# First-stage stores on GpSimd's queue, a new order at layer changes, and side products moved ahead

### What is the reference?

```python
X = np.fft.rfft(x, axis=1)                      # x: 2 batches x 3008 tokens x 256, float32
F = (filt_r + 1j * filt_i)[None, :, :]
y = np.fft.irfft(X * F, n=3008, axis=1).reshape(6016, 256)
gate = 1.0 / (1.0 + np.exp(-(y @ w_gate)))      # 256 -> 1536
z = gate * (y @ w_val) @ w_out                  # 1536 -> 256
h = z @ w_in                                    # 256 -> 2048
return (h * (1.0 / (1.0 + np.exp(-1.702 * h)))) @ w_out2    # 2048 -> 256
```

### Which lines change?

The stores of batch 1's stage A leave SyncE's queue for GpSimd's, in quarters: the last quarter, which lies under `ring1`, after the sums of the first two weights, the others one in each of the first three steps. SyncE's stores of the first two weights stand ahead of its wait for `c_stored`. The last feed of a phase goes through its blocks in the order D, C, A, B, ScalarE copies the finished accumulators at an earlier place in its order (`empty_acc`), and VectorE splits block D ahead of block B's gating in layer 2. The side job stands two products earlier in a gate step (kind "G") and in a layer 2 step (kind "U"); ScalarE's part of it (`leave_job`) moves too.

```diff
--- before.py
+++ after.py
@@ -109,6 +109,8 @@
 
 def feed_order(q):
 
+    if last_feed(q):
+        return BLOCK_D, BLOCK_C, BLOCK_A, BLOCK_B
     return (BLOCK_D, BLOCK_A, BLOCK_C, BLOCK_B) if first_feed(q) else (BLOCK_A, BLOCK_D, BLOCK_C, BLOCK_B)
 
 
@@ -517,6 +519,7 @@
         down_high, down_ready = sem("down_high"), sem("down_ready")
         x_raw, x_sums, x_high, x_ready = sem("x_raw"), sem("x_sums"), sem("x_high"), sem("x_ready")
         y_sums, y_high, y_ready = sem("y_sums"), sem("y_high"), sem("y_ready")
+        a1_late_stored = sem("a1_late_stored")
         p1_done, u1_done, u2_done = sem("p1_done"), sem("u1_done"), sem("u2_done")
         out_a, out_c, out_b = sem("out_a"), sem("out_c"), sem("out_b")
         forked, p5_done, p5_kept = sem("forked"), sem("p5_done"), sem("p5_kept")
@@ -679,14 +682,10 @@
             store_c_rest()
             for q in range(1, DOWN_RING - 1):
                 load_down(q)
-            sp.wait_ge(a_evac, A_CHUNKS + GAP1)
-            store_a1(0, 2 * GAP1)
-            sp.wait_ge(late_evac, GAP2)
-            store_a1(2 * GAP1, NH)
+            for n in range(2):
+                store_up(n)
             sp.wait_ge(c_stored, 64)
             load_d(2)
-            for n in range(2):
-                store_up(n)
 
             def load_b_bg(j):
 
@@ -726,7 +725,8 @@
                 if phase[0] == 2 and g == 2 and x_target(phase) is not None:
                     load_d(2 * x_target(phase) + 1)
                 if phase == (1, 0) and g == 10:
-                    sp.wait_ge(a1_stored, 64)
+                    sp.wait_ge(a1_stored, 96)
+                    sp.wait_ge(a1_late_stored, 32)
                     sp.wait_ge(x_ready, 14)
                     for j in (BC_CHUNKS, BC_CHUNKS + 1):
                         load_b_bg(j)
@@ -795,11 +795,24 @@
                     pool.dma_start(out.rearrange("(k p) n -> p k n", p=P)[:, :, tile_columns(2 * p + t)],
                                    o_sb[:, 2 * t:2 * t + 2, 0:pair_width(p)]).then_inc(out_stored, 16)
 
+            def store_a1(part):
+
+                i0 = part * NH // 4
+                for h in range(2):
+                    pool.dma_start(a_dram[1, :, h * NH + i0:h * NH + i0 + NH // 4, :],
+                                   x_fg[h * SLOTS:(h + 1) * SLOTS, i0:i0 + NH // 4, 0, :]
+                                   ).then_inc(a1_late_stored if part == 3 else a1_stored, 16)
+
             for n in range(2):
                 sums_of_w(n)
+            pool.wait_ge(a_evac, A_CHUNKS + GAP1)
+            pool.wait_ge(late_evac, GAP2)
+            store_a1(3)
             for n, (phase, g) in enumerate(STEPS):
                 if (m := up_build_place(phase, g)) is not None:
                     sums_of_w(m)
+                if phase == (1, 0) and g < 3:
+                    store_a1(g)
                 if g == 3 - phase[0] and n >= SETS[1] and PHASES[PHASES.index(phase) - 1][0] == 1:
                     sums_of_y(PHASES[PHASES.index(phase) - 1][1])
                 if g == 2 and n >= SETS[1] and PHASES[PHASES.index(phase) - 1][0] == 2:
@@ -890,7 +903,8 @@
                 w = pair_width(p)
                 if i == ORDER[0]:
                     if p == 1:
-                        act.wait_ge(a1_stored, 64)
+                        act.wait_ge(a1_stored, 96)
+                        act.wait_ge(a1_late_stored, 32)
                     else:
                         act.wait_ge(out_b, last_step((1, p - 1)) + 1)
                 act.wait_ge(x_raw, 4 * (p - 1) + (2 if i < 2 else 4))
@@ -998,14 +1012,16 @@
                 layer, p = phase
                 before = PHASES[PHASES.index(phase) - 1] if n >= SETS[1] else None
                 fork(n)
+                if before and g == 3 - layer:
+                    empty_acc(before, 0)
                 keep_p5(n)
                 if n == 0:
                     for i in FIRST_ORDER[3:]:
                         high_of_first(i)
                 if n and kind(n - 1) != "G":
                     high_of_gated(n - 1, BLOCK_B)
-                if before and g == 3 - layer:
-                    empty_acc(before, 0)
+                if before and layer == 1 and g == 1:
+                    empty_acc(before, 1)
                 if (m := up_build_place(phase, g)) is not None:
                     high_of_w(m)
                 if (q := down_build_place(phase, g)) is not None:
@@ -1022,26 +1038,24 @@
                     high_of_prod(j)
                 if kind(n) == "G":
                     score(n, BLOCK_A)
+                    leave_job(phase, g)
                     score(n, BLOCK_D)
                     score(n, BLOCK_C)
-                    leave_job(phase, g)
                     score(n, BLOCK_B)
                 if kind(n) == "V":
                     high_of_gated(n, BLOCK_A)
-                    if before and g == 1:
-                        empty_acc(before, 1)
                     high_of_gated(n, BLOCK_D)
                     leave_job(phase, g)
                     high_of_gated(n, BLOCK_C)
                 if kind(n) == "U":
                     score(n, BLOCK_A)
+                    if before and g == 0:
+                        empty_acc(before, 1)
+                    leave_job(phase, g)
                     high_of_gated(n, BLOCK_A)
                     score(n, BLOCK_D)
                     score(n, BLOCK_C)
                     high_of_gated(n, BLOCK_D)
-                    leave_job(phase, g)
-                    if before and g == 0:
-                        empty_acc(before, 1)
                     score(n, BLOCK_B)
                     high_of_gated(n, BLOCK_C)
             high_of_gated(len(STEPS) - 1, BLOCK_B)
@@ -1206,6 +1220,7 @@
             low_of_first(5)
             low_of_first(1)
             for n, (phase, g) in enumerate(STEPS):
+                layer = phase[0]
                 if (j := c_place(phase, g)) is not None:
                     direct(j)
                     cross(j)
@@ -1238,8 +1253,11 @@
                     low_of_gated(n, BLOCK_A)
                     gated(n, BLOCK_D)
                     gated(n, BLOCK_C)
+                    if layer == 2:
+                        low_of_gated(n, BLOCK_D)
                     gated(n, BLOCK_B)
-                    low_of_gated(n, BLOCK_D)
+                    if layer == 1:
+                        low_of_gated(n, BLOCK_D)
                     low_of_gated(n, BLOCK_C)
                     low_of_gated(n, BLOCK_B)
                 if n == 0:
@@ -1422,11 +1440,11 @@
                     down(n, 2)
                     product(n, 2)
                     down(n, 3)
+                    job(n)
                     product(n, 7)
                     down(n, 4)
                     product(n, 3)
                     down(n, 5)
-                    job(n)
                     product(n, 4)
                     down(n, 6)
                     down(n, 7)
@@ -1437,10 +1455,13 @@
                     product(n, 6)
                     product(n, 2)
                     down(n, 1)
+                    if kind(n) == "G":
+                        job(n)
                     product(n, 7)
                     product(n, 3)
                     down(n, 2)
-                    job(n)
+                    if kind(n) == "V":
+                        job(n)
                     product(n, 4)
                     down(n, 3)
             q = len(FED) - 1
```

### Where does the old version spend its time?

How to read it: one execution, slowest core, us unless ns; L and a number is a source line. 1 busy time by engine, 2 the same in 40 slices (tenths; PEclk the granted TensorE clock), 3 DMA queues, 4 the chain that set the end, 5 groups by cost and what they waited for, 6 DMA issues and landing times.

```text
span 1203.6 us, 15207 instructions
## 1 busy us (share of the span) xinstructions
PE 1147.7 (95%) x5026; PEld 914.7 (76%) x5026; DVE 735.2 (61%) x1151; ACT 681.9 (57%) x1205; POOL 132.5 (11%) x150
## 2 busy tenths in 40 slices
PE   8875989999999999999999999999999999999998
PEld 2343877777788788788888788888788888788787
DVE  0553566776777677567655566555567555567564
ACT  4643465566666656555655556555556555556554
POOL 0431240102322000012000012000101000100000
PEclk9898999999999999999999999999999999999999
DMA  9978456555556665534455434555343454343530
GB/s 375 359 224 292 166 202 238 197 181 166 193 187 220 236 220 194 181 116 145 145 191 178 161 120 145 175 186 178 127 145 119 175 189 158 133 142 141 180 114 33
DMA packets 66265, 217.50 MB, mean 181 GB/s; under 512 B 6204, under 2 KB 28092, under 8 KB 65080
## 3 DMA queue, kind: packets, MB, share of 16 engines
q1 hardware_dynamic: 63947, 210.50, 50.6%
q0 software_dynamic: 1376, 5.18, 1.1%
q10 hardware_dynamic: 865, 0.86, 0.3%
HBM read 172.08 MB, written 44.43 MB: 180 GB/s over the span
## 4 chain that ended last, share of the span: by engine, by line
PE 79%; DMA 6%; DVE 5%; ACT 4%; SPq 3%; issue 3%; POOL 0%; DVEq 0%; ACTq 0%; POOLq 0%
PE pre L1332 15%; PE pre L1334 14%; PE pre L1333 14%; PE acc L1332 11%; PE acc L1334 11%; PE acc L1333 11%; PE pre L1304 2%; SPq L578 2%; DMA x_fg<-x_dram 2%; DVE sig L1193 1%; DMA d_in<-c_scratch 1%; ACT swap_bg L836 1%; DMA b_main<-a_scratch 1%; ACT ring L982 1%; DMA up_scratch<-ups 1%
## 5 line engine op out<-in xcount | busy, mean ns | idle before, releaser
L1332 PE MATMUL pre<-area,ups 128*128 128x512 f32 (+1 forms) x840 | 332.9, 396 | 26.7 <-DVE h_d L1179 17.0
L1333 PE MATMUL pre<-area,ups 128*128 128x512 f32 (+1 forms) x840 | 325.2, 387 | 0.0
L1334 PE MATMUL pre<-area,ups 128*128 128x512 f32 (+1 forms) x840 | 325.2, 387 | 0.0
L982 ACT CAST ring<-sig 128x512 fp32r<-128x512 f32 (+1 forms) x336 | 204.9, 612 | 195.4 <-DVE sig L1193 195.4
L1199 DVE TENSOR_TENSOR ring<-sig,ring 128x512 fp32r<-128x512 f32 (+1 forms) x336 | 229.0, 702 | 122.2 <-ACT ring L982 119.5
L1332 PE MATMUL acc<-ring,downs 128*128 128x512 f32 (+1 forms) x672 | 261.1, 389 | 12.8 <-DVE ring L1199 8.1
L1334 PE MATMUL acc<-ring,downs 128*128 128x512 f32 (+1 forms) x672 | 259.7, 387 | 0.0
L1333 PE MATMUL acc<-ring,downs 128*128 128x512 f32 (+1 forms) x672 | 259.5, 386 | 0.0
L1332 PEld LDWEIGHTS pre<-area,ups 128*128 128x128 f32 x840 | 158.0, 188 | 76.4 <-DVE h_d L1179 21.1
L1193 DVE TENSOR_TENSOR sig<-sig,pre 128x512 f32<-128x512 f32 (+1 forms) x252 | 166.8, 672 | 80.3 <-ACT sig L972 78.2
L972 ACT ACTIVATE sig<-pre 128x512 f32<-128x512 f32 (+1 forms) x252 | 147.1, 585 | 67.0 <-PE pre L1334 64.5
(11 more groups left out here) (97 smaller groups left out, 684.6 us busy)
## 6 DMA issues: line engine op xcount, KB each, us to landing
ups<-up_scratch SPq DMA_DIRECT2D x100, 896.0 KB, 4.7
downs<-down_scratch SPq DMA_DIRECT2D x70, 512.0 KB, 5.2
up_scratch<-ups SPq DMA_DIRECT2D x20, 896.0 KB, 3.5
x_fg<-x_dram SPq DMA_DIRECT2D x8, 1024.0 KB, 12.7
down_scratch<-downs SPq DMA_DIRECT2D x14, 512.0 KB, 4.2
filt_bg<-filt_dram SPq DMA_DIRECT2D x12, 512.0 KB, 6.6
ups_raw<-w_dram SPq DMA_DIRECT2D x20, 256.0 KB, 3.1
d_in<-c_scratch SPq DMA_DIRECT2D x16, 288.0 KB, 5.5
```

What stands on the lines that cost most here:

```text
L982: nc.scalar.copy(ring(q, pos)[0][:, 0:w], sig[:, pos, 0:w]).then_inc(gh_ready, 1)
L1332: nc.tensor.matmul(dst, wh, h, start=start, stop=False, skip_group_check=onto)
L1333: nc.tensor.matmul(dst, wh, l, start=False, stop=False, skip_group_check=onto)
L1334: return nc.tensor.matmul(dst, wl, h, start=False, stop=stop, skip_group_check=onto)
```

### How long did it take before?

| what | value |
|---|---|
| median of 3 runs | 1204.02 us (1201.97 to 1204.86) |
| the profiled execution | 1205.46 us, its span 1203.6 us |
| TensorE matmul busy | 1147.7 us (95%) |
| VectorE busy | 735.2 us (61%) |
| ScalarE busy | 681.9 us (57%) |
| GpSimd busy | 132.5 us (11%) |
| `pre` matmuls of L1332, idle before them | 26.7 us |
| `acc` matmuls of L1332, idle before them | 12.8 us |
| queue q1 (SyncE), share of 16 DMA engines | 50.6% |
| queue q0 (GpSimd), share of 16 DMA engines | 1.1% |
| chain that ended last: TensorE's share | 79% |

### Faster or slower?

New time over old: 1.0103, so slower.

The changed kernel takes 1216.63 us (median of 4 runs, 1214.23 to 1217.97) where the kernel before takes 1204.44 us in the same comparison: a ratio of 1.0103, with a 95% interval of 1.0081 to 1.0125. The profiled execution took 1217.97 us, its span is 1216.1 us.

The account below looks back on a forecast made before the run. The prediction took SyncE's queue to bound the start, with TensorE nearly always busy elsewhere. Its terms, 13 + 3.5 + 3 - 3, gave about 16.5 us and a forecast of 1187.5 us, range 1181 to 1197.

Parts of the forecast that it names:

- Moving the batch 1 product ahead of two products: Within a step: gives the swap and multiplication about 2 us more, covering 4.2 us in twelve waits; counted as 3.5 us.
- 13 of the 14.9 us: At the start: estimated gain once batch 1's first-stage stores leave SyncE's queue, from TensorE's 12.57 us wait and slower matmuls.
- near 92: At the start: when the first step ends and the raw load can leave, near 92 us.
- at about 103: At the start: when the weight is split, about 103 us, just before TensorE needs its merge.
- The layer changes were to win 3 us and lose 3 us: Finishing one tile's accumulators first covers most of 3.9 us; 8.1 us of split waits may grow by some 3 us.
- The prediction's way to a slower kernel: Weight sums delayed as before, long wait stays, late D splits stall layer changes: about 1208 us; slower by over 0.3%: 0.04.

### Why was the prediction wrong?

The forecast was 1187.5 us, 16.5 us faster; the kernel became 12.2 us slower (1204.44 to 1216.63 us). The main cause is the place of the side product. With it alone put back, and all else as changed, the kernel took 1195.28 us, 9.4 us less than the kernel before: the earlier place costs 21.3 us, and the other parts together gain 9.4 us.

- **"Moving the batch 1 product ahead of two products" was to win 3.5 us.** This is the step that failed. It looked at the one wait the move removes, the 4.2 us for the product that follows the job, and not at what the job itself waits for. In layer 2 steps the job needs `d_in`, the input of the filter's stage D. The load of every second one stands in SyncE's queue behind a weight load that waits for the end of the step, so it does not leave earlier when the job comes earlier: TensorE waited 9.6 us for it in four waits (0.4 us before), and after the three waits of about 3 us the granted clock fell. Moving that one load ahead of the weight loads, with the side product in its new place, brought the time from 1216.63 to 1200.17 us. This load is the largest single cost, about 16.5 us, of which up to 1.7 us may be the clock after another wait.
- **In gate steps** the same look at one wait failed in another place: there the job needs the low part of stage B's input (`bl_bg`), which VectorE makes in the same step behind a merge and, in some steps, behind other splits. The 4.2 us of waits after the job became 14.6 us ahead of it. With the side product put back in the gate steps alone the kernel took 1211.07 us, 5.6 us less. The timeline of the changed kernel at the longest of these waits shows that ScalarE has the high part (`bh_bg`) ready at 290.21 us and VectorE finishes two other splits first; no run changed VectorE's order, so this cause is read from the trace alone:

```profile
289.57 1.29 DVE L1125 TENSOR_TENSOR ups<-ups_raw,ups 128x896 fp32r<-128x896 f32 x1
289.59 0.62 ACT L859 CAST bh_bg<-b_bg 128x512 fp32r<-128x512 f32 x1
...
290.79 0.68 DVE L1161 TENSOR_TENSOR area<-ys,area 128x512 fp32r<-128x512 f32 x1
...
291.39 0.68 DVE L1107 TENSOR_TENSOR bl_bg<-b_bg,bh_bg 128x512 fp32r<-128x512 f32 x1
...
292.21 0.47 PE L1350 MATMUL pre<-bh_bg,mat_bh 128*128 128x512 f32 x1 [2.35 <-DVE bl_bg L1107]
```

- **"13 of the 14.9 us" at the start were to go**, because SyncE's queue was held for 21.63 us by issuing stores. This step failed too: the bound was the backlog of the DMA engines, not the queue that issues into it. With the stores on GpSimd's queue the weight store was issued near 72 us and landed near 102 us, the long wait stayed at 12.0 us, and the stores alone, put into the kernel before, brought 2.2 us (1202.41 us, with a long wait of 11.7 us). With two of the quarters issued later, on the same queue, the weight store landed 6.5 us sooner after its issue and the long wait fell from 12.0 to 5.5 us (1212.17 us, a gain in time that is not clear of noise). Even there the first step, whose end the raw load also waits for, ended at 95.84 us and not near 92, and the weight was split at 106.61 us and not at about 103. That the backlog was also what held SyncE's queue for 21.63 us fits these numbers, but no run shows it by itself. The Trainium skill, "DMA: Bandwidth & Descriptors", section "Issuing engines are not separate DMA queues", says that issuing from several engines at once "will only save the time on the sequencer"; the trace agrees: in the changed kernel the DMA engines' share is 0.96 or more in each 10 us from 70 to 100 us.
- **The layer changes were to win 3 us and lose 3 us.** They won more: the waits for copied accumulators, 3.9 + 0.8 us, are gone, and the waits for splits did not grow by 3 us but fell from 8.1 to 3.4 us. No run has this part alone. From the runs, 9.4 us for all but the side job less 2.2 us for the stores leave about 7 us. The trace of the kernel with the side product put back bears that out: it has 4.7 us fewer of each of these two kinds of wait than the kernel before and 3.0 us more of waits for merged blocks (0.2 to 3.2 us).

If the parts add up, the three errors make up the miss of 29 us: 11 us too much at the start, 25 us at the side job (a loss of 21.3 for a gain of 3.5), and 7 us the other way at the layer changes. The prediction's way to a slower kernel, about 1208 us, had the long wait stay because the quarters on GpSimd delay the weight sums, and stalls from late splits of block D. The long wait did stay, but for another reason: in the changed kernel the sums began at 110.04 us, as soon as the raw load had landed (102.10 + 7.87 us). The stalls did not come.

### What carries over to other kernels?

Moving work earlier in an in-order queue removes the wait behind it and uncovers the waits for its own inputs: before the move, find for each input when its producer can issue it, and what stands ahead of the producer in its own queue. When the move is wanted, move the load with it; here one line gave 16.5 us. A queue that is long in issuing stores is a sign to look at the share of the DMA engines: where they are full, as here, another queue changed only the place of the wait, and what made the urgent store land earlier was fewer bytes ahead of it (23.9 us after its issue in place of 30.4, with 1.57 MB less).

### What did the runs show of the hardware?

A wait of TensorE costs more than its length when the clock falls behind it. After waits of 3.06, 2.80 and 3.42 us in the changed kernel the granted clock went from full speed (2.4 GHz) to the lower level (1.2 GHz), where a matmul takes 0.63 instead of 0.39 us; with the load moved, 9.6 us of waits less brought 16.5 us. The Trainium skill, "TensorE: Matmul & The Clock Gate", "Part 1: The HAM clock gate", names these two levels and calls the lower one the default, released by activity; the rows agree on the two levels. The length of the wait does not settle it. A wait of 2.35 us, for the low part of stage B's input, was followed by a clock of 0.83 in its 10 us in the changed kernel, and the same wait of 2.35 us by full speed with the load moved ahead. With the three quarters issued in the third step a wait of 3.02 us for `d_in` was followed by full speed (1.00 from 535 to 545 us), and with the weight stores ahead of batch 0's one of only 2.02 us by 0.83 (906 to 916 us). So a wait of 2 to 3 us may or may not cost the clock, and these runs do not say on what it depends.
